# 7-bit digits in the search of the trips, a weight split placed ahead of the output scatters, and filler matmuls with early counts in the first search

## What was changed

- The trips search by digits of 7, 7, 7, 7 and 4 bits (five digits, thresholds at shifts 25, 18, 11, 4 and 0) in place of 2 bits and six times 5 bits (seven digits). A digit has two steps between VectorE and TensorE instead of three: 24 counting matmuls with up to 128 thresholds give the counts by threshold directly, where before six matmuls counted four token columns at once and four more with an identity folded the quarters.
- A compare covers up to 128 thresholds for 24 values a partition, in two halves that stand behind different chunks (HALF and READY).
- The slot sums of the token list are one batch of 24 matmuls, not two of 12. Token table and edge table now live in the one-hot tile, in bf16.
- GpSimd splits the third w1 piece of the next trip ahead of the three scatters and the fourth behind the first scatter; the last trip is written out by itself. ScalarE makes these pieces' high halves ahead of the relu of chunks 0 and 1. SyncE waits for a trip's scatters one trip later in its program.
- In the first search TensorE gets filler matmuls (128 columns, bf16, result unused) around its steps, the table of the coarse thresholds is built between its digits, and the first two count steps of the second search stand between the transposes of the first gather.

```diff
+            LOOP_SHIFTS = [25, 18, 11, 4, 0]
+            LOOP_JNS = [P, P, P, P, 16]
...
-            FINAL = 3 * (DIGITS + 1)
-            RI = FINAL + 3
+            FINAL = 2 * len(LOOP_SHIFTS)
+            RI = FINAL + 2
             NEXT = 2
...
+            READY = [("h", 23), ("a", 23), ("h", 3), ("a", 2), ("a", 4), ("a", 6), ("h", 10), ("a", 9), ("a", 10), ("h", 14),
+                     ("h", 15), ("h", 17), ("h", 19)]
+            SUMMED = [("a", 22), ("a", 23), ("h", 4), ("h", 5), ("a", 5), ("a", 7), ("h", 11), ("h", 12), ("a", 11), ("a", 12),
+                      ("h", 16), ("a", 16)]
+            HALF = {0: ("h", 22), 2: ("h", 2), 4: ("a", 3), 6: ("h", 8), 8: ("a", 10), 11: ("a", 14)}
...
@@ SyncE
-                with sp.Fori(0, NE) as r:
...
+                later_loads(0)
+                first_loads(1)
+                with sp.Fori(1, NE) as r:
+                    later_loads(r)
+                    sp.wait_ge(t_sc, 16 * CT * r)
+                    sp.sem_inc(t_free, 1)
                     first_loads(r + 1)
-                    sp.wait_ge(t_sc, 16 * CT * (r + 1))
-                    sp.sem_inc(t_free, 1)
+                sp.wait_ge(t_sc, 16 * CT * NE)
...
@@ GpSimd, end of a trip
+                    if last:
+                        for c in (0, 2, 1):
+                            store_rows(r, c)
+                    else:
+                        split_w1(r + 1, 2)
+                        store_rows(r, 0)
+                        split_w1(r + 1, 3)
+                        store_rows(r, 2)
+                        store_rows(r, 1)
...
@@ ScalarE
                         if what == "h":
                             act.wait_ge(t_h, SLOTS * r + s + 1)
+                        if what == "h" and s < 2:
+                            hi_w1(r, s + 2)
                         if what == "h" and s < FC:
                             act.wait_ge(t_y, used(r, s - 3))
                             act.activation(hT[0][:, s % 3, :], psH[s % 2][:, 0:CAP], ACT.Relu).then_inc(t_hh, 1)
-                            if s + 2 < FC:
+                            if 4 <= s + 2 < FC:
                                 hi_w1(r, s + 2)
...
@@ VectorE, exchange_half (new)
+                    elif k < FINAL:
                         l(dve.tensor_reduce(sm[:, 0, 0:1], psR[:, 96:96 + NE], AX.X, ALU.max))
                         if d == 1:
-                            first_key(l)
...
+                            first_key(l, LOOP_SHIFTS[0])
+                        else:
+                            l(dve.tensor_copy(passed_i[:], sm[:, 0, 0:1]))
...
+                        l(dve.tensor_scalar(thrJ[:, j0:LOOP_JNS[d]], stepsJ[:, j0:LOOP_JNS[d]], LOOP_SHIFTS[d], key[:, 0:1], ALU.logical_shift_left, ALU.bitwise_xor))
+                        at_least(0, TT // 2, thrJ, LOOP_JNS[d])
...
@@ TensorE, sums
-                    if k < FINAL and k % 3 == 0:
-                        for t in range(0, TT, QT):
-                            last = pe.matmul(psR[:, 0:QT * NE], passes[:, t:t + QT, :].rearrange("p t j -> p (t j)"), isbest[:, t:t + QT, :].rearrange("p t e -> p (t e)"),
-                                             start=(t == 0), stop=(t == TT - QT), skip_group_check=True)
-                    elif k < FINAL and k % 3 == 1:
-                        for n in range(QT):
-                            last = pe.matmul(psR[0:JN, 64:64 + NE], ident16[:, n * JN:(n + 1) * JN], spread[:, n * NE:(n + 1) * NE],
-                                             start=(n == 0), stop=(n == QT - 1), skip_group_check=True)
+                    J = LOOP_JNS[min(k // 2, len(LOOP_JNS) - 1)]
+                    if k < FINAL and k % 2 == 0:
+                        for t in range(TT):
+                            last = pe.matmul(psR[0:J, 64:64 + NE], onehot[:, t, 0:J], isbest[:, t, :],
+                                             start=(t == 0), stop=(t == TT - 1), skip_group_check=True)
...
@@ TensorE, first search
                 for d in range(DIGITS + 1):
+                    keep_warm(10)
                     digit(d)
+                keep_warm(28)
                 pe.wait_ge(t_fin, 1)
                 earlier().then_inc(t_fout, 1)
+                keep_warm(36)
                 for g in range(4):
                     pe.wait_ge(t_fin, 2 + g)
                     slots(g * TT // 4, (g + 1) * TT // 4).then_inc(t_fout, 1)
-                sums(1, 0)
-                sums(1, 1)
+                    keep_warm(4)
+                keep_warm(36)
                 for c in range(CT):
                     transpose_x(0, c, FIRST_X[c])
+                    if c < NEXT:
+                        sums(1, c)
+                    keep_warm(6)
```

More of the change, by code:

```diff
@@ L692, in attention_moe_mlp @@
             minus_slope = sbuf("minus_slope", [P, GC], F32, ctx)
-            OG = 12
             DIGIT, DIGITS = 5, 6
             JN = 2 ** DIGIT
-            QT = 4
-            assert QT * JN == P and TT % QT == 0
-            tk = sbuf("token_table", [P, NE * TT], F32, ctx)
+            LOOP_SHIFTS = [25, 18, 11, 4, 0]
+            LOOP_JNS = [P, P, P, P, 16]
+            assert all(2 ** (a - z) == j for a, z, j in zip([32] + LOOP_SHIFTS, LOOP_SHIFTS, LOOP_JNS))
             best = sbuf("best", [P, TT], F32, ctx)
             rt = sbuf("router_rows", [P, 10, TT], F32, ctx)
-            past = sbuf("past_edge", [P, CT + 1, TT], F32, ctx)
             edges = sbuf("edges", [P, CT + 1], F32, ctx)
@@ L705, in attention_moe_mlp @@
             isbest = sbuf("is_best", [P, TT, NE], BF16, ctx)
[L706 to L711, removed]
+            thrJ = sbuf("digit_thresholds", [P, P], I32, ctx)
+            stepsJ = sbuf("digit_steps", [P, P], I32, ctx)
+            flags = sbuf("digit_flags", [P, NE], BF16, ctx)
+            late_thr = sbuf("first_thresholds", [P, P], I32, ctx)
+            first_thr = sbuf("coarse_thresholds", [P, JN], I32, ctx)
+            late_sign = st2[:, 0, 0:P].bitcast(I32)
             iota_far = sbuf("iota_far", [P, NE], F32, ctx)
@@ L720, in attention_moe_mlp @@
             iota_c = sbuf("iota_c", [P, P], F16, ctx)
-            onehot = sbuf("onehot", [P, OG, P], BF16, ctx)
-            passes = onehot[:, 0:TT * JN // P, :].rearrange("p a (b j) -> p (a b) j", j=JN)
+            onehot = sbuf("onehot", [P, TT, P], BF16, ctx)
+            tk = onehot[:, TT - 2:TT, :].rearrange("p a b -> p (a b)")[:, 0:NE * TT]
+            past = onehot[:, TT - 1, 0:(CT + 1) * TT].rearrange("p (c t) -> p c t", t=TT)
             who = sbuf("who", [P, TT, 2], BF16, ctx)
@@ L780, in attention_moe_mlp @@
             LAG = 2
-            LINKS = 58
+            LINKS = 50
             ORDER = []
@@ L790, in attention_moe_mlp @@
                     ORDER += [("a", s - n) for n in range(LAG - 1, -1, -1)]
-            FINAL = 3 * (DIGITS + 1)
-            RI = FINAL + 3
+            FINAL = 2 * len(LOOP_SHIFTS)
+            RI = FINAL + 2
             NEXT = 2
[L796 to L801, removed]
+            READY = [("h", 23), ("a", 23), ("h", 3), ("a", 2), ("a", 4), ("a", 6), ("h", 10), ("a", 9), ("a", 10), ("h", 14),
[3 more added lines that the diff above has]
+            HALF = {0: ("h", 22), 2: ("h", 2), 4: ("a", 3), 6: ("h", 8), 8: ("a", 10), 11: ("a", 14)}
             assert len(SUMMED) == RI and len(READY) == RI + 1
             PARTS = {o: [k for k in range(RI + 1) if READY[k] == o] for o in ORDER}
+            HALVES = {o: [k for k in HALF if HALF[k] == o] for o in ORDER}
+            assert all(ORDER.index(HALF[k]) <= ORDER.index(READY[k]) for k in HALF)
             SUMS = {o: [k for k in range(RI) if SUMMED[k] == o] for o in ORDER}
@@ L806, in attention_moe_mlp @@
                 assert ORDER.index(READY[k]) <= ORDER.index(SUMMED[k])
-                assert k + 1 == NEXT or ORDER.index(SUMMED[k]) <= ORDER.index(READY[k + 1])
+                assert k + 1 == NEXT or ORDER.index(SUMMED[k]) <= ORDER.index(HALF.get(k + 1, READY[k + 1]))
             LISTED = ORDER.index(READY[RI]) + 2
@@ L848, in _, with later_loads @@
                 first_loads(0)
-                with sp.Fori(0, NE) as r:
+                def later_loads(r):
                     e = sp.value_load(estar[0:1, 0:1], min_val=0, max_val=NE - 1)
@@ L894, in _, with store_rows, trip @@
                 split_w2(0, 1)
-                with pool.Fori(0, NE) as r:
-                    split_w1(r, 2)
-                    split_w1(r, 3)
+                split_w1(0, 2)
+                split_w1(0, 3)
+                def store_rows(r, c):
+                    pool.wait_ge(t_o[c % 2], r + 2 if c % 2 else 2 * r + 3 + c // 2)
+                    pool.sem_inc(t_hold[0], 1)
+                    pool.indirect_dma_start(out, bass.IndirectOffsetOnAxis(ap=idx_now[:, c:c + 1], axis=0), osb[:, c, :], None,
+                                            bounds_check=N - 1, oob_is_err=False).then_inc(t_sc, 16)
+                def trip(r, last):
                     for c in range(2, FC):
@@ L910, in _ @@
```

(107 more changed lines are left out.)

8 lines of the change are left out of this document (3 added, 5 removed).

## The program it belongs to

```python
# q, k, v: [4, 8, 768, 64]; 8 global keys, a local window of 96
scores = q @ k.T / 8 - slope[h] * dist, kept where key < 8 or 0 <= i - j < 96
x = (softmax(scores) @ v) laid out as [3072, 512]
logits = x @ w_gate                       # [3072, 8]
# all (token, expert) pairs from the largest logit down: a token goes to the
# expert if it has none yet and the expert holds fewer than 384 tokens
for e in range(8):                        # exactly 384 tokens an expert
    out[mask[e]] = relu(x[mask[e]] @ w1[e]) @ w2[e]     # 512 -> 1024 -> 512
h = out @ w_in                            # 512 -> 2048
out = (relu(h) + alpha * minimum(h, 0)) @ w_out         # 2048 -> 512
```

## Baseline

| | |
|---|---|
| time, median of 3 | 1144.86 us |
| the profiled execution | 1144.79 us, span 1142.8 us, mean granted clock 0.974 |
| TensorE matmuls (PE) | 1073.5 us busy, 94% |
| VectorE (DVE) | 605.4 us, 53% |
| ScalarE (ACT) | 467.9 us, 41% |
| GpSimd (POOL) | 431.2 us, 38% |
| chain that ended last | TensorE 74%, issue 2%, GpSimd 2%, VectorE 2% |

### One profiled run, no edit

The page is one execution under the profiler, slowest core; times in us unless marked ns, Lnnn a source line. Parts: engine busy times, 40 slices in busy tenths (PEclk is TensorE's granted clock), DMA queues, the critical chain, the costliest instruction groups (busy, mean ns, idle before and its releaser), DMA issues.

```text
span 1142.8 us, 22381 instructions
## 1 busy us (share of the span) xinstructions
PE 1073.5 (94%) x7479; PEld 944.1 (83%) x7479; DVE 605.4 (53%) x1939; ACT 467.9 (41%) x1137; POOL 431.2 (38%) x422
## 2 busy tenths in 40 slices
PE   5999999339999999999999999999999999999997
PEld 4888787229888988898889888988888898889886
DVE  6887877564462446344534544454356344634462
ACT  4777777013334333433343343324332433243323
POOL 3767300034226422542353245324522452254225
PEclk9999999559999999999999999999999999999999
DMA  5888653023012301220221113011301130123012
GB/s 128 208 226 218 177 143 98 12 83 93 1 38 74 92 0 39 86 76 0 64 92 46 30 48 106 19 37 46 110 9 37 46 117 3 37 64 101 0 37 73
DMA packets 135615, 83.22 MB, mean 73 GB/s; under 512 B 83920, under 2 KB 118736, under 8 KB 135568
## 3 DMA queue, kind: packets, MB, share of 16 engines
q1 hardware_dynamic: 128928, 60.86, 19.7%
q0 software_dynamic: 6640, 21.76, 6.2%
HBM read 70.02 MB, written 12.58 MB: 72 GB/s over the span
## 4 chain that ended last, share of the span: by engine, by line
PE 74%; issue 2%; POOL 2%; DVE 2%; ACT 0%; POOLq 0%; DMA 0%; DVEq 0%
PE b_bank L1271 25%; PE b_bank L1273 22%; PE b_bank L1272 22%; POOL out_dram L915 1%; PE b_bank L1266 1%; POOL w_lo L875 1%; PE b_bank L1250 1%; PE b_bank L1246 1%; PE b_bank L1236 1%; PE b_bank L1253 0%; PE b_bank L1224 0%; ACT x_gathered L974 0%; DVE onehot L1063 0%; DVE onehot L1041 0%; DMA x_gathered<-x_rows,idx_next 0%
## 5 line engine op out<-in xcount | busy, mean ns | idle before, releaser
L907 POOL TENSOR_TENSOR hT_lo<-g,hT_hi 128x384 fp32r<-128x384 f32 x128 | 130.2, 1017 | 377.9 <-ACT hT_hi L962 377.7
L1205 DVE SCALAR_TENSOR_TENSOR g<-neg,minus_slope,g 128x384 f32<-128x384 f32 x128 | 80.3, 627 | 197.2 <-ACT neg L959 197.2
L1271 PE MATMUL b_bank<-yT_hi,wi_hi 128*128 128x384 f32 x512 | 178.8, 349 | 0.0
L1273 PE MATMUL b_bank<-yT_hi,wi_lo 128*128 128x384 f32 x512 | 172.3, 337 | 0.0
L1272 PE MATMUL b_bank<-yT_lo,wi_hi 128*128 128x384 f32 x512 | 171.9, 336 | 0.0
L1271 PE MATMUL b_bank<-wo_hi,hT_hi 128*128 128x512 f32 x384 | 155.1, 404 | 0.0
L1272 PE MATMUL b_bank<-wo_lo,hT_hi 128*128 128x512 f32 x384 | 151.2, 394 | 0.0
L1273 PE MATMUL b_bank<-wo_hi,hT_lo 128*128 128x512 f32 x384 | 151.2, 394 | 0.0
L958 ACT ACTIVATE g<-b_bank 128x384 f32<-128x384 f32 x128 | 62.9, 491 | 209.8 <-PE b_bank L1273 209.8
L875 POOL TENSOR_TENSOR w_lo<-w_stage,w_hi 128x512 fp32r<-128x512 f32 x66 | 85.0, 1288 | 89.2 <-ACT w_hi L923 88.8
L962 ACT ACTIVATE hT_hi<-g 128x384 fp32r<-128x384 f32 x128 | 67.2, 525 | 120.7 <-DVE g L1205 120.7
(11 more groups left out here) (184 smaller groups left out, 2069.3 us busy)
## 6 DMA issues: line engine op xcount, KB each, us to landing
w_stage<-in_moe_w_dram SPq DMA_DIRECT2D x134, 256.0 KB, 2.8
arena<-in_q_dram SPq DMA_DIRECT2D x24, 256.0 KB, 3.3
arena<-in_k_dram SPq DMA_DIRECT2D x24, 256.0 KB, 4.3
arena<-in_v_dram SPq DMA_DIRECT2D x24, 256.0 KB, 3.9
x_rows<-arena SPq DMA_DIRECT2D x24, 256.0 KB, 2.7
stage<-in_moe_w_in_dram POOLq DMA_DIRECT2D x16, 256.0 KB, 4.4
stage<-in_moe_w_out_dram POOLq DMA_DIRECT2D x16, 256.0 KB, 4.3
arena<-in_v_dram SPq DMA_DIRECT2D x16, 32.0 KB, 2.3
```

Source lines behind the costliest of these rows:

```text
L907: pool.tensor_tensor(hT[1][:, s % 3, :], g32[:, s % 2, :], hT[0][:, s % 3, :].bitcast(F32), ALU.subtract).then_inc(t_gr, 1)
L1205: dve.scalar_tensor_tensor(g32[:, s % 2, :], neg[:], minus_slope[:, g:g + 1], g32[:, s % 2, :], ALU.mult, ALU.add).then_inc(t_ga, 1)
L1271: pe.matmul(dst, stat[0], mov[0], start=first, stop=False)
L1273: return pe.matmul(dst, stat[1], mov[0], start=False, stop=last_)
```

## Forecast, written ahead of the run

The prediction took TensorE to bound the trips. From 1144.9 us it took 14.5 (search), 4 (split) and 2.5 (fillers, first search) and added 2 (long compares): 1126 us, range 1119 to 1135.

## Measured

The edit saved 1.2% of the run time.

The changed kernel takes 1131.18 us, the median of four runs (1130.59 to 1131.60), beside 1144.29 us for the kernel before on the same chip: a ratio of 0.988 (95% interval 0.987 to 0.989), 13.1 us less. The prediction was 1126 us with a range of 1119 to 1135.

What follows compares the result with a forecast made beforehand.

Steps and rivals of the forecast that it cites:

- The price of a digit: TensorE in the trips' search: small matmuls plus 0.20 us per return, 1.06 us an old digit, 1.15 us a new one.
- The total for the digits of a trip: TensorE's search in a trip: 7.4 us for seven old digits, 5.8 us for five new ones.
- the search by itself: Search in the trips: fewer digits and one slot-sum batch save about 1.8 us a trip, 14 to 15 us over eight.
- Splitting the third w1 piece ahead of the scatters: Head of a trip: takes most of the 0.6 us gap before the third hidden chunk in seven trips, 4 us.
- The fillers and the first search: First search and first trip: fillers raise the 0.50 clock, some 2 us, plus 1 to 2 us; 2.5 us in the sum.
- the second half of the term: First search: with the clock raised by fillers, its transposes and counts return another 1 to 2 us.
- The long compares on the path: VectorE in the trips: compares grow about 12 us a trip, mostly in idle time, costing some 2 us in all.
- its strongest other side: Trips: long compares delay activated chunks or GpSimd's splits; TensorE starves 3 us in each of eight, about 1150 us; slower 0.06.

Runs made afterwards that it cites:

- the full flags: Kernel before the change, seven digits kept, only the flags' matmul contracting over all 128 rows instead of 32: 1139.55 us beside 1144.76 us, ratio 0.995.

## Review

### Why the prediction came out right, and where its terms were off

**The main cause of the gain is the shape of the search's small matmuls, more than their number.** The change took 13.1 us off 1144.3 us. The 7-bit search without the other parts took 9.5 us. But the old search, with its seven digits and its 24 interruptions a trip, took 14.9 us off (1129.83 us) when only its flags matmul was widened from 32 to 128 rows and its fold matmuls from 32 to 128 columns. What a small batch costs is read from the starts of the large matmuls around it: what they move beyond their usual 0.174 us (384 columns) or 0.232 us (512 columns). A small batch on a part of the array costs the stream of large matmuls 0.18 us more than one on the whole: a flags matmul 0.30 us with 16 or 32 rows and 0.13 us with 128, the fold 0.38 us with 32 columns and 0.20 us with 128. The old search had two such batches in each of its seven digits, 14 a trip; the new one has a full flags matmul and no fold, except in its last digit, where two batches are partial. Twelve fewer at 0.18 us are 2.2 us a trip, and the losses of the digits, waits left out, fell by 2.1 us, from 6.6 to 4.5 us: nothing is left for their number. No run put partial tiles into the new search, so this last step is arithmetic on the measured losses.

The Trainium skill, TensorEngine Tiling (Array Packing), section "Key Properties", states that changing the tiling mode drains TensorE. The traces fit that, with 0.18 us for an excursion in and out, part of it ahead of the small batch and part behind it; they show the lost time and not the drain itself, and the page gives no figure.

**The price of a digit was right in sum and wrong in its parts.** The prediction charged 0.20 us for every return to the large matmuls: 1.06 us for an old digit, 1.15 us for a new one. Measured, an old digit lost 0.94 us (0.255 counting, 0.384 fold, 0.305 flags) and a new one 0.83 us (0.705 and 0.125), without waits. Both were over-priced by the same cause, since the return of 0.20 us had been read behind a fold of 32 columns and applied to full batches, whose return is about 0.1 us. The chain before the change showed it: behind six full counting matmuls the first large one held it for 0.27 us, not for 0.37 us. The total for the digits of a trip came out as forecast all the same: 6.62 us before and 5.05 us after (0.5 us of it waits), 1.6 us less, where the prediction had 7.4 and 5.8. The agreement is luck: the new digit was over-priced more than the old one, and waits that were not in the term made up for it. A forecast in these terms for the old search with full tiles would have been no change, where 14.9 us were measured.

In time, the search by itself is the largest miss: 14.5 us forecast, 9.5 us measured. Most of what is missing is lost in front of the third hidden chunk of a trip, which starts 6.58 us behind the copy of the output rows in the kernel before, in the search alone and in the old search with full tiles, whatever TensorE saved ahead of it. With the search alone the wait in front of it grew from 0.68 to 1.19 us, about 3.5 us over seven trips.

**Splitting the third w1 piece ahead of the scatters: forecast 4 us, measured 3.4 us.** That is the 1135.25 us of the search alone against 1131.87 us with the split added. The size is right, but not for the reason given. The prediction took the 4 us from the wait that stood in the kernel before, 0.6 us a trip. Of that the changed kernel still loses most: 0.44 us in front of the third chunk, where 0.68 us were lost before. What the split mainly took away is the longer wait, 1.19 us, that the new search alone had brought.

**The fillers and the first search: forecast 2.5 us, measured little more than nothing in the time.** Against the changed kernel without them (1131.87 us) the fillers return 1.4 us in the trace, by a granted clock of 1.00 instead of 0.50 under the first chunk, and 0.7 us in the medians, which is inside their intervals. The step that failed is the second half of the term, 1 to 2 us from faster transposes and counts. The granted clock was 0.50 through the digits in spite of fillers (207.4 to 248.4 us), was at 1.00 until 251.8 us, and was 0.50 again under the last two transposes, which took 1.12 and 1.11 us as before. And the first chunk started 0.9 us later after the attention than before. By the traces, what held it is the early compare, which now has 3,072 elements a partition in two halves and stands beside the gathers. GpSimd's gathers and VectorE's compare before, in the timeline:

```profile
246.83 1.47 POOL L885 DMA_INDIRECT x_gathered<-x_rows,idx_next  x1 [0.30 <-issue]
248.60 1.01 POOL L885 DMA_INDIRECT x_gathered<-x_rows,idx_next  x1 [0.31 <-issue]
...
246.44 0.96 DVE L1063 TENSOR_TENSOR onehot<-best,first_thresholds 128x768 bf16<-128x768 f32 x1
```

and after:

```profile
247.75 2.27 POOL L891 DMA_INDIRECT x_gathered<-x_rows,idx_next  x1 [0.30 <-issue]
250.32 1.34 POOL L891 DMA_INDIRECT x_gathered<-x_rows,idx_next  x1 [0.30 <-issue]
...
247.35 3.43 DVE L1084 TENSOR_TENSOR onehot<-best,first_thresholds 128x1536 bf16<-128x1536 f32 x2
```

The second and third gather are issued in 2.27 and 1.34 us instead of 1.47 and 1.01 us while the compare runs, 1.1 us more, and the last transposes wait for that. A gather that starts while a compare is under way takes about as much longer than 1.01 us as the compare has left: 0.57 us were left before, and 1.37 and 0.47 us of a half after, for 0.46, 1.26 and 0.33 us more. The changed kernel without fillers, with the same compare, shows the same 2.26 and 1.34 us. No run took the early compare away, so this part is read from the traces alone.

The Trainium skill, GPSIMD Engine Reference, section "Specifications", states that GpSimd shares its SBUF interfaces with VectorE and that VectorE instructions with two SBUF inputs contend. The trace agrees: the compare has two such inputs, and the gather that began 0.39 us into one took 2.27 us, where one that met none took 1.01 us.

**The long compares on the path: forecast 2 us in all, read from the trace as about 5 us, and not for their length alone.** In the fourth trip TensorE loses time to them in three places: a counting batch that waits for its compare (1.02 us lost instead of 0.705), the start of the dense MLP (0.32 us), and the last accumulation, whose activated chunk comes late behind a compare (0.2 us). The first is there in four of the seven trips between copies, so it is 0.5 to 0.8 us a trip, 4.9 us over the seven. It comes from the weight splits' new place as much as from the compare: beside GpSimd's splits the second half of that compare took 5.88 us, where a half takes 1.76 us alone:

```profile
589.56 5.88 DVE L1084 TENSOR_TENSOR onehot<-best,digit_thresholds 128x1536 bf16<-128x1536 f32 x1
...
590.04 1.30 POOL L881 TENSOR_TENSOR w_lo<-w_stage,w_hi 128x512 fp32r<-128x512 f32 x1
591.28 1.30 POOL L885 TENSOR_TENSOR w_lo<-w_stage,w_hi 128x512 fp32r<-128x512 f32 x1
592.53 1.29 POOL L881 TENSOR_TENSOR w_lo<-w_stage,w_hi 128x512 fp32r<-128x512 f32 x1
```

It ended 1.62 us behind the last of these splits. In the trips where two splits followed one another it took about 4.6 us and the batch waited for nothing; with the search alone, where the splits stand behind the scatters, the same half took 2.39 us and the batch lost 0.71 us. The compare ahead of the last accumulation is of this kind too, with 2.83 us beside one split. The second place, where the compare has its 1.76 us and length alone counts, in VectorE's timeline after:

```profile
618.34 1.76 DVE L1084 TENSOR_TENSOR onehot<-best,digit_thresholds 128x1536 bf16<-128x1536 f32 x1
620.01 0.61 DVE L1252 SCALAR_TENSOR_TENSOR g<-neg,minus_slope,g 128x384 f32<-128x384 f32 x1
```

and GpSimd's and TensorE's:

```profile
621.32 1.01 POOL L920 TENSOR_TENSOR hT_lo<-g,hT_hi 128x384 fp32r<-128x384 f32 x1 [8.20 <-ACT hT_hi L984]
...
622.00 0.34 PE L1320 MATMUL b_bank<-yT_hi,wi_lo 128*128 128x384 f32 x1
622.38 0.50 PE L1318 MATMUL b_bank<-wo_hi,hT_hi 128*128 128x512 f32 x1
```

The compare ends at 620.1 us, the first activated chunk follows at once, its low half is ready at 622.33 us, and TensorE, which could have gone on at 622.17 us, starts at 622.38 us. So the danger that the prediction named as its strongest other side, compares that hold back the activated chunks, was real, with 0.5 to 0.8 us a trip where it had put 3 us.

### What to carry to other kernels

Price a small matmul inside a stream of large ones by what the starts of the large ones lose around it, and look at the shape in the row: where it uses a part of the rows or columns of the array, widen it with zeros or unread columns before redesigning the algorithm. When an engine gets faster, look at the waits at the seams again: over a third of what the full flags saved came back as waits, in front of weight pieces that had chains of their own. A long VectorE compare beside GpSimd's gathers or splits has a price even where VectorE itself has time: here the one that started second took longer, by up to 4.1 us.

### What the runs showed of the hardware that was not expected

A single flags matmul costs the stream 0.30 us with 16 or 32 contraction rows and 0.13 us with 128, although the wider one does more work; the same 0.18 us appears with 32 or 16 stationary columns. The full batches cost 0.13 us for one small matmul, 0.26 us for six and 0.71 us for 24, which is about 0.10 us for the interruption and 0.025 us for each matmul.

A compare of 128x1536 that starts first keeps its 1.76 us, and a weight split by GpSimd that starts 0.4 us behind it takes 2.48 us instead of 1.29 us. Where the split starts 0.1 us ahead, it keeps its 1.30 us and the compare takes 2.83 us.

The fillers did not bring the clock up through the digits: from 208 to 248 us TensorE was busy for 29.4 of 40 us with them, and the granted clock stayed at 0.50; in the kernel without them it was busy for 9.4 us from 210 to 248 us, at the same 0.50. With fillers the clock was at 1.00 from 248.4 us, near the end of a batch of 40 in a row, at 0.50 again from 251.8 us, and at 1.00 from 255.2 us, ahead of the first chunk at 256.6 us.
